# Other places in on-chip memory for the same tiles of an attention and two-layer MLP kernel

## The diff under test

The block that declares the weights' ring, the layer outputs (`hid`, `x_rows` and the rounded ones in the same places) and `elem` moves from before the first and late tiles to behind them, so that the first and late tiles lie at the bottom of each partition. A tile `spare` of 576 float32, which nothing reads or writes, is declared behind the late tiles. By the declared sizes the late tiles and `spare` take 84,224 bytes of a partition; the first tiles take nearly as much. No instruction is changed.

```diff
@@ -81,20 +81,6 @@
-        w_raw = sb("w_raw", [P, RING * 8, P])
-        w_hi = sb("w_hi", [P, ENTRY[-1] + 8, P], F32R)
-        w_lo = sb("w_lo", [P, ENTRY[-1] + 8, P], F32R)
-        with ExitStack() as same_place:
-            hid_r = same_place.enter_context(nc.sbuf_tensor("hid_rounded", [P, F2, WT], F32R))
-            x_rows_r = same_place.enter_context(nc.sbuf_tensor("x_rows_rounded", [P, KC, WT], F32R))
-        hid = sb("hid", [P, F2, WT])
-        x_rows = sb("x_rows", [P, KC, WT])
-        elem = [sb(f"elem{i}", [P, TC]) for i in range(4)]
-        g_col = sb("g_col", [P, KC])
-        s_col, b_col = sb("s_col", [P, 1]), sb("b_col", [P, 1])
-        to_line = sb("to_line", [P, 8])
-
-
         early = ExitStack()
@@ -125,6 +111,20 @@
         parts = sb("parts", [P, 7, 2, KH, HT], F32R)
         w_hi_b, w_lo_b = sb("w_hi_b", [P, 3, 4, P], F32R), sb("w_lo_b", [P, 3, 4, P], F32R)
         first, second, fourth = sb("first", [P, 2, HT]), sb("second", [P, 2, HT]), sb("fourth", [P, 2, HT])
+        spare = sb("spare", [P, 576])
+
+        w_raw = sb("w_raw", [P, RING * 8, P])
+        w_hi = sb("w_hi", [P, ENTRY[-1] + 8, P], F32R)
+        w_lo = sb("w_lo", [P, ENTRY[-1] + 8, P], F32R)
+        with ExitStack() as same_place:
+            hid_r = same_place.enter_context(nc.sbuf_tensor("hid_rounded", [P, F2, WT], F32R))
+            x_rows_r = same_place.enter_context(nc.sbuf_tensor("x_rows_rounded", [P, KC, WT], F32R))
+        hid = sb("hid", [P, F2, WT])
+        x_rows = sb("x_rows", [P, KC, WT])
+        elem = [sb(f"elem{i}", [P, TC]) for i in range(4)]
+        g_col = sb("g_col", [P, KC])
+        s_col, b_col = sb("s_col", [P, 1]), sb("b_col", [P, 1])
+        to_line = sb("to_line", [P, 8])
```

## What the kernel has to compute

```python
B, H, S, D = (2, 8, 768, 64); block, window = (32, 16)
k_sum = k.reshape(B, H, nb, block, D).max(axis=3)
v_sum = v.reshape(B, H, nb, block, D).mean(axis=3)
scores_l = where(|i - j| < window, scale * q @ k.T, -1e9)
scores_s = scale * q @ k_sum.T + log(block)
a = softmax(concat(scores_l, scores_s))
attn = a @ concat(v, v_sum)                 # as 1536 x 512
# first block: d_model 512, d_ff 1536
xn = x / sqrt(mean(x * x) + 1e-06) * rms_g
x = (silu(xn @ w_gate) * (xn @ w_val)) @ w_out
# second block: d_ff 2048
h = x @ w_in; r = maximum(h, 0)
out = (s * (r * r) + b) @ w_out2
```

## Baseline

| | before |
|---|---|
| median of 3 runs | 633.04 us (632.65 to 633.24) |
| the profiled execution's own time | 633.38 us |
| its span | 631.6 us |
| TensorE busy | 616.6 us (98%) |
| VectorE busy | 407.8 us (65%) |
| ScalarE busy | 299.1 us (47%) |
| GpSimd busy | 107.0 us (17%) |
| mean granted TensorE clock | 0.997 |

### Its profile

One profiled execution on the slowest core, in us unless ns is written; L12 is line 12 of the kernel. 1 busy time (PEld: TensorE's weight loads), 2 busy tenths in 40 slices (PEclk: granted clock), 3 DMA queues, 4 the chain that ended last, 5 costly groups with the idle time before them and its releaser, 6 DMA issues.

```text
span 631.6 us, 9127 instructions
## 1 busy us (share of the span) xinstructions
PE 616.6 (98%) x3225; PEld 502.0 (79%) x3225; DVE 407.8 (65%) x758; ACT 299.1 (47%) x618; POOL 107.0 (17%) x180
## 2 busy tenths in 40 slices
PE   9999999999998899999999999999999999899997
PEld 5798888878786777888888888888888887788886
DVE  7898767654387667757887878843388785643311
ACT  5865444532455644045454355613158778532211
POOL 6744324246316133000000000000000000000000
PEclk9999999999998999999999999999999999999999
DMA  9961721324331213222112123010201122200003
GB/s 306 294 198 35 242 89 51 87 88 136 104 104 67 67 39 96 67 100 67 66 34 67 56 78 101 34 33 0 101 2 66 34 101 100 80 21 1 0 1 133
DMA packets 25292, 52.88 MB, mean 84 GB/s; under 512 B 7584, under 2 KB 11808, under 8 KB 25248
## 3 DMA queue, kind: packets, MB, share of 16 engines
q1 hardware_dynamic: 24096, 50.21, 24.7%
q10 hardware_dynamic: 1152, 2.10, 0.9%
HBM read 49.16 MB, written 3.15 MB: 83 GB/s over the span
## 4 chain that ended last, share of the span: by engine, by line
PE 79%; issue 11%; POOL 5%; ACT 2%; DVE 1%; DMA 1%; SPq 0%; POOLq 0%; ACTq 0%; DVEq 0%
PE mlp L584 11%; PE mlp L586 11%; PE mlp L585 11%; PE scores L584 4%; PE scores L586 4%; PE scores L585 4%; POOL probs L2054 3%; PE mlp L820 2%; PE mlp L821 2%; PE mlp L822 2%; POOL w_hi L2078 2%; PE attn_out L584 1%; PE attn_out L586 1%; PE attn_out L585 1%; PE turns L537 1%
## 5 line engine op out<-in xcount | busy, mean ns | idle before, releaser
L584 PE MATMUL mlp<-x_hi,w_hi 128*128 128x512 f32 (+1 forms) x192 | 71.7, 373 | 0.0
L585 PE MATMUL mlp<-x_lo,w_hi 128*128 128x512 f32 (+1 forms) x192 | 69.1, 360 | 0.0
L586 PE MATMUL mlp<-x_hi,w_lo 128*128 128x512 f32 (+1 forms) x192 | 69.1, 360 | 0.0
L2054 POOL TENSOR_SCALAR probs<-probs,row_inv 128x184 f32<-128x184 f32 x88 | 44.3, 519 | 99.9 <-DVE row_inv L1516 99.9
L584 PE MATMUL mlp<-parts,w_hi 128*128 128x512 f32 x132 | 52.2, 395 | 0.0
L586 PE MATMUL mlp<-parts,w_lo 128*128 128x512 f32 x132 | 51.9, 394 | 0.0
L1476 DVE TENSOR_TENSOR w_lo<-w_raw,w_hi 128x1024 fp32r<-128x1024 f32 x36 | 47.8, 1328 | 2.6 <-POOL w_hi L2078 2.6
L1757 DVE TENSOR_TENSOR hid_rounded<-hid,x_rows_rounded 128x1024 fp32r<-128x1024 f32 x16 | 19.4, 1224 | 45.0 <-ACT x_rows_rounded L1262 45.0
L2078 POOL TENSOR_SCALAR w_hi<-w_raw 128x1024 fp32r<-128x1024 f32 x36 | 41.2, 1146 | 29.1 <-PE mlp L586 17.4
L1024 ACT ACTIVATE probs<-probs,neg_max 128x184 f32<-128x184 f32 x88 | 38.5, 439 | 15.1 <-DVE neg_max L1503 14.9
L1129 ACT ACTIVATE w_hi<-w_raw 128x1280 fp32r<-128x1280 f32 x20 | 25.3, 1267 | 34.9 <-DVE w_raw L1655 17.6
(11 more groups left out here) (318 smaller groups left out, 1588.5 us busy)
## 6 DMA issues: line engine op xcount, KB each, us to landing
w_raw<-in_w_up SPq DMA_DIRECT2D x40, 512.0 KB, 3.6
w_raw<-in_w_down SPq DMA_DIRECT2D x16, 512.0 KB, 3.5
w_raw<-in_w_down SPq DMA_DIRECT2D x8, 384.0 KB, 3.1
w_raw<-in_w_down_pairs SPq DMA_DIRECT2D x6, 512.0 KB, 3.6
qT<-in_q_t SPq DMA_DIRECT2D x11, 256.0 KB, 4.8
kT<-in_k_t SPq DMA_DIRECT2D x4, 464.0 KB, 4.9
kT<-in_k_t SPq DMA_DIRECT2D x4, 400.0 KB, 5.7
v_all<-in_v_win SPq DMA_DIRECT2D x6, 256.0 KB, 7.0
```

Of the source, the lines that this page charges most:

```text
L584: pe.matmul(acc, wh, hi, start=first, stop=False, skip_group_check=onto)
L585: pe.matmul(acc, wh, lo, start=False, stop=False, skip_group_check=onto)
L586: return pe.matmul(acc, wl, hi, start=False, stop=final, skip_group_check=onto)
L2054: last = pool.tensor_scalar(p_h, p_h, row_inv[side(tau)][:, h:h + 1], 0.0, ALU.mult, ALU.add)
```

## Expected

The prediction took TensorE to bound the kernel and summed its terms to 0, as the change only shifts tiles and adds no instruction, wait or transfer. It forecast 633.0 us, range 630.0 to 636.0.

## On the chip

The edit saved 0.76% of the run time.

The changed kernel takes 627.73 us (median of 4 runs, 627.68 to 629.55) against 633.03 us before. The ratio is 0.9924, 95% interval 0.9912 to 0.9937: 5.3 us or 0.8% faster. The change was forecast to do nothing, and the measured time lies outside the range.

The account below looks back on a forecast made before the run.

Parts of the forecast that it names:

- The step that the kernel is bound by TensorE: Everywhere the change acts, TensorE bounds the kernel: busy 616.6 of 631.6 us, 79% of the last-ending chain its matmuls.
- The step that no instruction, wait or transfer changes: Whole kernel: the change only shifts tiles, so the sum is 0 unless an access takes another time at another place.
- the step that waits would not bring much: VectorE's and GpSimd's weight work shows only through TensorE's 15.0 us of waits; a tenth changed moves 1.5 us at most.
- the reading of 395 against 389 ns: Matmuls on parts against hid_rounded: tiles far apart read in the same time within 1.6%; neighbours in the stream fit too.
- The question asked of the places: Whether matmul reads take another time at another place, judged from parts (to move down) and hid_rounded (to move up).
- The way to the other side: From 250 us on, reads meeting other engines' writes lengthen slots 1%: 3.8 us, 636.8 us; opposite equally open; slower 0.26.

## Review

### Why the prediction was wrong

**The main cause of the measured 5.3 us** is that operands which TensorE reads together lay at different offsets within 256 bytes, and now lie at the same. Before, `parts`, `x_hi` and `x_lo` began at a multiple of 256 and the ring of split weights 128 past one; the change puts both 128 past one. The matmuls of 512 columns that read those tiles take about 4 ns less each, the 968 on `parts` 4.4 ns and the 384 on `x_hi` and `x_lo` 4.0 ns, 5.8 us in all, on an engine that is busy for 98% of the span. It is shown from four sides, against 633.03 us for the kernel before: 128 unused bytes in front of those tiles, with nothing relocated, gave 627.88 us; 256 bytes 633.03 us; moving every tile up by 128, which keeps the differences, 633.14 us; and the changed kernel with 128 bytes more in `spare`, which keeps the relocation and brings the difference back, 632.94 us. With the weights put on the offset of `parts` and off that of the layer outputs, the 395 ns moved from the matmuls on `parts` to those on the layer outputs, which had taken 389. It is not only a matmul's own two operands that count: 240 of the 968 on `parts` had weights (`w_hi_b`, `w_lo_b`) at the offset of `parts` before as well, and still gained 2.6 ns each; the other 728 gained 5.0.

**The step that the kernel is bound by TensorE was right** and is why so small a thing shows: 5.8 us less of matmuls came out as 5.3 us less of time, and TensorE's idle time stayed at 15 us (15.0 before, 15.3 after).

**The step that no instruction, wait or transfer changes was right**, and so was the step that waits would not bring much. An operation of VectorE and one of GpSimd on the weights took 1,334 and 1,152 ns, after 1,328 and 1,146 before.

**The step that failed** was the reading of 395 against 389 ns. The prediction had the two numbers side by side, for matmuls of one shape, one clock and one engine, and put what the 6 ns are worth at 0 in the sum: tiles far apart are read in the same time within 1.6%, and the neighbours in the stream may explain the rest. The 1.6% was the effect itself: that term measured 5.8 us of TensorE's time. Multiplied by the 968 matmuls on `parts`, 6 ns gives 5.8 us as an upper bound, against a range of 3 us to each side. (That it equals the measured 5.8 us is chance: `parts` gave 4.3 us of it and `x_hi` and `x_lo` 1.5.) The difference was judged small in per cent of one instruction and never multiplied out.

**The question asked of the places was the wrong one.** It was whether a tile far up is read more slowly than one far down. It is not: `hid_rounded` at 54,400 before and at 138,624 after takes 389 and 390 ns. The addresses, which follow from the declared sizes, would have shown that in the two groups compared `hid_rounded` (389 ns) shares its offset within 256 bytes with `w_hi`, and `parts` (395 ns) does not.

**The way to the other side named the right object and the wrong reason.** It let each matmul's slot grow or shrink by 1% from 250 us on, by meetings with other engines' writes, called both directions equally open, and priced them at 3.8 us, which already lay outside the range of 3 us to each side. The slot did move, by 2% for `parts` with `w_hi` (232 to 227 ns). Other engines were not needed for it: where no instruction of VectorE, ScalarE or GpSimd ran during a matmul of `parts` with `w_hi` or `w_lo`, the mean slot was still 230.4 ns before (49 matmuls) and 226.6 after (48); the transfers' writes were not looked at in this way. The two durations alone gave the size of what was at stake and not its sign; with the offsets known, the sign follows too, since the group at 389 ns had nothing to gain and kept its offset to the weights.

**What stays open** is the mechanism inside the chip. A weight load (188 ns) overlaps the matmuls around it, and neighbours count: with 64 unused bytes in front of the first and late tiles (634.58 us), 64 matmuls of `hid_rounded` with `w_hi`, which agree in their offset, had a slot of 237.6 ns instead of 226.1 when a matmul on `parts` followed. A meeting of the two streams of reads would fit; it was argued, not tried. The Trainium skill, page "TensorE: Matmul & The Clock Gate", section "Step-by-step: what each phase is for", says that the stationary and the streaming operand each come in by an SBUF read path of their own. By that alone their addresses would not matter to each other; here they do, by 4 to 6 ns in a matmul of about 390, so the measurement decides. The Trainium skill, page "SBUF — State Buffer", section "Operand start alignment", asks only that an operand begin at a multiple of its element size, and says that its runs timed nothing. All addresses here keep that rule, and the times still differ by 0.8%.

### What to carry to other kernels

When TensorE is the bound and its matmuls of one shape show two durations (here 389 and 395 ns), list the groups with the address of both operands within 256 bytes, and multiply the difference by the count before calling it small. Where it is worth it, try to put all tiles that are multiplied with each other, or right after each other, at the same offset within 256 bytes; small tiles between large ones can break that (here four of 4 to 32 bytes, 128 bytes in all), so declare them last or fill up behind them. A change that relocates much should be tried against the smallest padding that gives the same offsets: here 128 bytes did all that the reordering did.

### What the runs showed of the hardware

- A matmul of 128x512 with 4-byte operands and a weight load each takes a slot of 227 ns when all operands agree in their offset within 256 bytes, and 232 ns (median) when moving and stationary operand differ by 128; the granted clock was 1.00 in the stretches read.
- It shows in both roles: when the layer outputs were put off the weights' offset by 128 bytes, matmuls with activations moving and weights loaded went from 389 to 394 ns, and those with weights moving and activations loaded from 389 to 395.
- A difference of 64 bytes cost no less than one of 128: the kernel took 634.58 us against 632.88 for the kernel before in the same comparison, and neighbours whose own operands agree got slower (226.1 to 237.6 ns in 64 slots).
- At 256 columns the difference did not show: 64 matmuls on `x_lo` with `w_hi` took 281 ns before and 282 after, where those of 512 columns went from 400 to 396.
- The distance and the region did not matter: `parts` at 144,768 with `w_hi` at 17,536, and at 1,152 with `w_hi` at 101,760, both take 390 ns. Differences other than 0, 64 and 128, and 2-byte types, were not tried.
